# Attention and two MLPs on one core: where the softmax is normalised, and how the queries are cut for the product with v

### What is the reference?

```python
# q, k, v: (4, 8, 576, 64); f: (4, 8, 576)
scores = np.matmul(q, k.transpose(0, 1, 3, 2)) / np.sqrt(D)
cum = np.cumsum(np.log(np.clip(f, 0.0001, 1.0)), axis=-1)
scores = np.where(causal, -1e9, scores + cum[..., :, None] - cum[..., None, :])
attn = np.exp(scores - np.max(scores, axis=-1, keepdims=True))
attn = attn / (np.sum(attn, axis=-1, keepdims=True) + 1e-09)
attn_out = np.matmul(attn, v)
x = attn_out.transpose(0, 2, 1, 3).reshape(B * S, H * D)    # 2304 x 512
h = x @ w_in                                                # 2304 x 2048
x = np.maximum(0.01 * h, h) @ w_out                         # 2304 x 512
# second MLP: x @ w2_in (1024 wide), softmax-weighted, layer norm, @ w2_out
```

### What was edited?

The inverse sums no longer pass through ScalarE and TensorE. VectorE turns them in blocks of 32x32, SyncE stores them to DRAM (four transfers a pair), and loads them back later, spread over 64 rows a head, for one chunk of the MLP at a time, into the buffer that will hold the low part of that chunk. VectorE adds the two halves of the output straight into xT, unnormalised, and GpSimd multiplies a chunk of xT by the loaded rows before it is split for the MLP. That split now stands at tiles 10 to 13 of the chunk before, where it stood at 4 to 7. The product with v is cut into 256 and 320 queries.

```diff
+            def put_rinv(hp):
+                sp.wait_ge(rinv_turned, hp + 1)
+                for a_ in range(QUADS):
+                    sp.dma_start(rinv_dram[bass.ds(hp, 1), :, 32 * a_:32 * a_ + 32].rearrange("h c q -> (h c) q"),
+                                 rinv_t[32 * a_:32 * a_ + 16, :]).then_inc(rinv_out, 16)
+            def load_rows(cn):
+                p = cn % 2
+                last_batch = chunk_parts(cn)[-1][0]
+                sp.wait_ge(rinv_out, 16 * QUADS * PPB * (last_batch + 1))
+                if cn >= 2:
+                    sp.wait_ge(h_ready, NF * (cn - 1))
+                for b, s0, s1, at in chunk_parts(cn):
+                    for hh in range(2):
+                        rows = rinv_dram[PPB * b:PPB * b + PPB, 8 * hh:8 * hh + QB, :].rearrange("k i q -> k (i q)")[:, s0:s1]
+                        sp.dma_start(f32(xl[p][D * hh:D * hh + D, :, at:at + s1 - s0]),
+                                     rows.unsqueeze(0).to_broadcast([D, KD, s1 - s0])).then_inc(rows_in, 16)
...
             def pair(hp):                                   # SyncE
                 for hh in range(2):
                     if not (known and 2 * hp + hh + 3 >= HEADS):
                         load_qk(hp + 1 + hh, 1 - hh, False)
-                    if not (known and hp == PAIRS - 1):
-                        load_v(hp + 1, hh, False)
-                        load_decay(hp + 1, hh, False)
+                    if hh == 0 and not (known and hp == 0):
+                        put_rinv(hp - 1)
+                    load_v(hp + 1, hh, False)
+                    load_decay(hp + 1, hh, False)
...
+            load_rows(0)
             pair(PAIRS - 2)
+            put_rinv(PAIRS - 2)
...
+            put_rinv(PAIRS - 1)
+            for n in range(WIN_AHEAD, WIN_AHEAD + 2):
+                load_win(n)
+            load_rows(1)
             for n in range(2, NF):
                 load_wout(n)
                 if n + WIN_AHEAD < NF:
                     load_win(n + WIN_AHEAD)
+
+            for cn in range(2, CHUNKS):
+                load_rows(cn)
...
+            def normalise(cn):                              # GpSimd
+                cols = slice(cn * CH, cn * CH + CH)
+                pool.wait_ge(rows_in, rows_loaded(cn))
+                pool.wait_ge(o_done, 4 * PPB * (chunk_parts(cn)[-1][0] + 1))
+                for k in range(KD):
+                    nc.gpsimd.tensor_tensor(xT[:, k, cols], xT[:, k, cols], f32(xl[cn % 2][:, k, :]), ALU.mult
+                                            ).then_inc(x_norm, 1)
...
             def pair(hp):                                   # GpSimd
                 for hh in range(2):
                     split_v(hp, hh, known and hp == 0)
+                    if known and hp == PAIRS - 2 and hh == 1:
+                        normalise(0)
                     if known and hp == PAIRS - 1 and hh == 0:
                         first_chunk()
                     if not (known and hp == PAIRS - 1):
                         split_qk(hp + 1, hh, False)
...
+            for cn in range(1, CHUNKS):                     # behind the 16 splits of w_in
+                normalise(cn)
...
             def chunk_hi(cn, p, k):                         # ScalarE
+                act.wait_ge(x_norm, KD * cn + k + 1)
                 nc.scalar.activation(xh[p][:, k, :], xT[:, k, bass.ds(cn * CH, CH)], ACT.Copy).then_inc(xs_hi, 1)
-            def spread_rinv(hp):
-                ...
-                nc.scalar.activation(rinv_wide[:], rinv[:, :, 0:QB].rearrange("p h i -> p i h").unsqueeze(3).to_broadcast(
-                    [P, QB, 2, D]), ACT.Copy).then_inc(rinv_spread, 1)
...
-                    if 4 <= n < 4 + KD and not last:
-                        chunk_hi(cn + 1, 1 - p, n - 4)
+                    if 10 <= n < 10 + KD and not last:
+                        chunk_hi(cn + 1, 1 - p, n - 10)
...
             def combine(hp, hh, half):                      # VectorE
-                nc.vector.tensor_tensor(o_pair[D * hh:D * hh + D, cols], bank[0:D, 6 + half, 0:HALF], o_low[:, cols],
+                q0, q1 = PV_COLS[half]                      # ((0, 256), (256, 576))
+                nc.vector.tensor_tensor(xflat[D * hh:D * hh + D, bass.ds(offset(hp) + q0, q1 - q0)],
+                                        bank[0:D, 6 + half, 0:q1 - q0], o_low[:, q0:q1],
                                         ALU.add).then_inc(o_done, 1)
...
             def reciprocal(hp):
-                nc.vector.reciprocal(rinv[:, :, 0:QB], sums_e[:, :, 0:QB]).then_inc(rinv_done, 1)
+                nc.vector.reciprocal(rinv_by_head, sums_e[:, :, 0:QB]).then_inc(rinv_done, 1)
+                dve.wait_ge(rinv_done, hp + 1)
+                if not (isinstance(hp, int) and hp == 0):
+                    dve.wait_ge(rinv_out, 16 * QUADS * hp)
+                nc.vector.transpose(rinv_t[:], rinv[:]).then_inc(rinv_turned, 1)
-            def normalise(hp, pair_offset, row):
-                dve.wait_ge(rinv_row, hp + 1)
-                dve.wait_ge(o_done, 4 * hp + 4)
-                nc.vector.tensor_tensor(xflat[:, bass.ds(pair_offset, S)], row, o_pair[:], ALU.mult
-                                        ).then_inc(x_done, 1)
...
-            def turn_rinv(hp, row):                         # TensorE
-                pe.wait_ge(rinv_spread, hp + 1)
-                for i in range(QB):
-                    ...
-                    turned_rinv = nc.tensor.transpose(row[:, P * i:P * i + rows], ...)
-            WEIGHED = (((0, 0), (0, 1)), ((0, 2),), ((1, 0), (1, 1)), ((1, 2),), ((1, 3), (1, 4)))
+            WEIGHED = (((0, 0), (0, 1)), (), ((1, 0), (1, 1)), ((1, 2),), ((1, 3), (1, 4)))
...
-                    if k == 6 and not first:
-                        pe.wait_ge(sc_read, STEPS * hp + STEPS - 1)
-                        turn_rinv(hp - 1, rinv_rows)
-                    if k == STEPS - 1 and not first and not last:
-                        pe.wait_ge(x_done, hp)
```

More of the change, by code:

```diff
@@ L60, in mlp_attention_kernel @@
     cum_dram = nc.dram_tensor("cum_scratch", [HEADS, S], F32, kind="Internal").ap()
+    rinv_dram = nc.dram_tensor("rinv_scratch", [PAIRS, 16, P], F32, kind="Internal").ap()
     y_dram = [nc.dram_tensor(f"y_scratch{p}", [P, FF2], F32, kind="Internal").ap() for p in range(2)]
@@ L104, in mlp_attention_kernel @@
         wout_raw = [place(f"wout_raw{p}", [P, 512], F32) for p in range(2)]
+        rinv = place("rinv", [P, 32], F32)
+        rinv_t = place("rinv_t", [P, 32], F32)
         late = top[0]
@@ L128, in mlp_attention_kernel @@
         o_low = place("o_low", [D, S], F32, a)
-        o_pair = place("o_pair", [P, S], F32, a)
         negmax = place("negmax", [P, 16], F32, a)
@@ L132, in mlp_attention_kernel @@
         sums_e = place("sums_e", [P, 2, 8], F32, a)
-        rinv = place("rinv", [P, 2, 8], F32, a)
-        rinv_wide = place("rinv_wide", [P, QB, 2, D], F32, a)
+        rinv_by_head = rinv[:, 0:16].rearrange("p (h i) -> p h i", h=2)[:, :, 0:QB]
         assert a[0] <= top[0]
@@ L209, in mlp_attention_kernel @@
         rinv_done = sem("rinv_done")
-        rinv_spread = sem("rinv_spread")
-        rinv_row = sem("rinv_row")
-        x_done = sem("x_done")
+        rinv_init = sem("rinv_init")
+        rinv_turned = sem("rinv_turned")
+        rinv_out = sem("rinv_out")
+        rows_in = sem("rows_in")
+        x_norm = sem("x_norm")
         win_dma = [sem(f"win_dma{p}") for p in range(2)]
@@ L278, in score_column, with chunk_parts, rows_loaded @@
             return 256 if k == 1 else 0
-        row_bank, row_column = score_bank(0), P
-        assert score_bank(1) == row_bank + 1 and row_column + S <= 512 + score_column(1)
-        rinv_rows = bank[:, row_bank:row_bank + 2, :].rearrange("p a b -> p (a b)")[:, row_column:row_column + S]
         FIRST_COLS = ((0, 2 * P), (2 * P, S))
-        last_rows = bank[:, 4:6, :].rearrange("p a b -> p (a b)")[:, 0:S]
+        def chunk_parts(cn):
+            parts, t = [], cn * CH
+            while t < cn * CH + CH:
+                b = t // S
+                end = min(cn * CH + CH, b * S + S)
+                parts.append((b, t - b * S, end - b * S, t - cn * CH))
+                t = end
+            return parts
+        def rows_loaded(cn):
+            return 16 * 2 * sum(len(chunk_parts(c)) for c in range(cn + 1))
+        PV_COLS = ((0, 2 * P), (2 * P, S))
         def turned_view(k, i):
@@ L325, in tile_bank_pair @@
             return bank[:, b:b + 2, :]
-        assert NF % 4 == 0 and hidden_bank(NF - 4) == tile_banks(0)[0] and row_bank == hidden_bank(2)
+        assert NF % 4 == 0 and hidden_bank(NF - 4) == tile_banks(0)[0]
         @block.sync
@@ L398, in _ @@
             WIN_AHEAD = 4
-            for n in range(WIN_AHEAD + 2):
+            for n in range(WIN_AHEAD):
                 load_win(n)
@@ L498, in split_v @@
                                         ).then_inc(v_lo, 1)
+            def normalise(cn):
[5 more added lines that the diff above has]
```

(74 more changed lines are left out.)

### Where does the old version spend its time?

How to read it: one execution, slowest core, us unless ns; L and a number is a source line. 1 busy time by engine, 2 the same in 40 slices (tenths; PEclk the granted TensorE clock), 3 DMA queues, 4 the chain that set the end, 5 groups by cost and what they waited for, 6 DMA issues and landing times.

```text
span 832.4 us, 15279 instructions
## 1 busy us (share of the span) xinstructions
PE 818.5 (98%) x4796; PEld 748.3 (90%) x4796; DVE 538.2 (65%) x1223; ACT 382.3 (46%) x869; POOL 263.8 (32%) x280
## 2 busy tenths in 40 slices
PE   6999999999999999999999999999999999999998
PEld 4888888888899999999999999999998888888886
DVE  6788888889879844344344434434446888888882
ACT  6898989899812111111111111111115566665643
POOL 4887878787865200000000000000355311111100
PEclk9999999999999999999999999999999999999999
DMA  7656666666244300000000000000140333433441
GB/s 173 151 149 157 152 161 152 154 152 155 82 127 132 96 26 1 1 1 1 1 1 1 1 1 1 1 1 1 38 139 26 127 115 127 138 135 122 137 139 51
DMA packets 57354, 69.19 MB, mean 83 GB/s; under 512 B 23456, under 2 KB 40480, under 8 KB 57312
## 3 DMA queue, kind: packets, MB, share of 16 engines
q1 hardware_dynamic: 57312, 68.62, 29.8%
HBM read 54.89 MB, written 13.71 MB: 82 GB/s over the span
## 4 chain that ended last, share of the span: by engine, by line
PE 94%; ACT 1%; DMA 1%; POOL 1%; issue 1%; DVE 1%; SPq 0%; DVEq 0%; ACTq 0%; POOLq 0%
PE bank L1102 24%; PE bank L1161 16%; PE bank L1202 10%; PE bank L1165 8%; PE bank L1082 8%; PE bank L1224 8%; PE bank L1047 6%; PE bank L1034 4%; PE bank L1030 4%; PE bank L1227 4%; PE bank L1058 1%; PE bank L1033 1%; DMA qk_raw<-in_qkT 1%; POOL w2outl L557 1%; DMA cum_scratch<-gate_cum 1%
## 5 line engine op out<-in xcount | busy, mean ns | idle before, releaser
L666 ACT ACTIVATE slope_h<-bank 128x384 f32<-128x384 f32 x96 | 47.2, 492 | 323.1 <-PE bank L1102 276.7
L909 DVE TENSOR_TENSOR g<-bank,slope_h 128x384 f32<-128x384 f32 x96 | 53.4, 556 | 192.1 <-ACT slope_h L666 192.1
L1102 PE MATMUL bank<-xh,winh 128*128 128x384 f32 x384 | 128.6, 335 | 0.0
L1161 PE MATMUL bank<-gh,wouth 128*128 128x384 f32 x384 | 128.4, 334 | 0.0
L1161 PE MATMUL bank<-gh,woutl 128*128 128x384 f32 x384 | 128.3, 334 | 0.0
L1102 PE MATMUL bank<-xl,winh 128*128 128x384 f32 x384 | 128.3, 334 | 0.0
L1102 PE MATMUL bank<-xh,winl 128*128 128x384 f32 x384 | 128.3, 334 | 0.0
L531 POOL TENSOR_SCALAR w2inh<-win_raw 128x512 fp32r<-128x512 f32 x8 | 5.3, 662 | 317.3 <-PE bank L1102 315.2
L595 ACT ACTIVATE sc<-sc,negmax 128x128 f32<-128x128 f32 (+4 forms) x160 | 96.1, 601 | 10.8 <-DVE negmax L810 9.6
L810 DVE CUSTOM_DVE_ANT_0 sc<-bank,dec 128x128 f32<-128x128 f32 (+4 forms) x160 | 86.1, 538 | 20.2 <-PE bank L1047 10.9
L816 DVE TENSOR_TENSOR ptl<-bank,pth 128x128 fp32r<-128x128 f32 (+4 forms) x160 | 76.9, 480 | 11.8 <-ACT pth L604 10.8
(11 more groups left out here) (111 smaller groups left out, 1757.0 us busy)
## 6 DMA issues: line engine op xcount, KB each, us to landing
qk_raw<-in_qkT SPq DMA_DIRECT2D x64, 288.0 KB, 4.4
dec<-cum_scratch SPq DMA_DIRECT2D x31, 288.0 KB, 3.4
y_scratch<-yq SPq DMA_DIRECT2D x17, 512.0 KB, 2.6
yT<-y_scratch SPq DMA_DIRECT2D x68, 128.0 KB, 2.8
win_raw<-in_w_in SPq DMA_DIRECT2D x24, 256.0 KB, 3.1
wout_raw<-in_w_out SPq DMA_DIRECT2D x18, 256.0 KB, 2.7
out_x<-o_t SPq DMA_DIRECT2D x18, 256.0 KB, 2.9
v_raw<-in_v SPq DMA_DIRECT2D x32, 128.0 KB, 3.1
```

What stands on the lines that cost most here:

```text
L1102: last = mm(o, w[:, n, k, :], x[:, k, :], start=(m == 0), stop=(m == len(passes) - 1))
L1161: mm(bank[:, 4 + k, 0:CH], w[:, n, P * k:P * k + P], gh[n % 2][:], start=(n == 0 and w is wouth), stop=False)
```

### How fast was the old version?

| | |
|---|---|
| median of 3 runs | 831.73 us (831.35 to 833.82) |
| the profiled execution | 834.19 us, its span 832.4 us |
| TensorE matmul busy | 818.5 us, 98% |
| TensorE weight load busy | 748.3 us, 90% |
| VectorE busy | 538.2 us, 65% |
| ScalarE busy | 382.3 us, 46% |
| GpSimd busy | 263.8 us, 32% |
| TensorE in the chain that ended last | 94% |

### Faster or slower?

New time over old: 1.0055, so slower.

The changed kernel takes 836.5 us (median of 4 runs, 835.92 to 837.65) against 831.95 us for the kernel before (831.35 to 833.82): a ratio of 1.0055 with a 95% interval of 1.0043 to 1.0067. It is slower by about half a per cent, where 14.7 us less were forecast (817.0 for 831.7).

What follows compares the result with a forecast made beforehand. The prediction took TensorE to set the pace in the attention: 831.7 us less 15.8 us of removed TensorE work plus 1.5 us of stalls gave 817.4. It predicted 817.0 us, with 80% between 813.5 and 823.

Steps and rivals of the forecast that it cites:

- The forecast's sum: Whole kernel: 831.7 less 15.8 off TensorE plus 1.5 for losses around the first chunk, giving 817.4 us.
- the 15.8 forecast: TensorE in the attention: 10.4 us from the inverse sums' transposes plus 5.4 us from the 32-column block's matmuls.
- the 1.0 forecast: Attention, each pair of heads: from 13.5 us to 12.5 us.
- what leaves TensorE shortens the kernel: Attention: TensorE, busy 17.87 of 18.00 us, sets the pace; work removed there shortens the kernel if other engines keep up.
- The two matmuls of the 32-column block: Product with v: 0.22 us a head in the trace, taken as 0.17 us over 32 heads, 5.4 us saved.
- The five transposes of the inverse sums: TensorE in the attention: they hold the chain 0.65 us a pair, 16 pairs, so 10.4 us saved.
- the forecast's 12.5 us: Attention: expected length of a pair after the change, with ScalarE's work at 11.6 us in it.
- the way to a slower kernel: SyncE's queue: stores delay loads, TensorE waits 1.5 us in 15 pairs, chunk 0 stall doubled: about 840 us; slower 0.05.
- GpSimd's four products ahead of the split of q and k: Last pair but one: products of about 1.0 us each precede a split TensorE needs; 1 to 2 us lost including chunk 1.
- The later chunks lost nothing: MLP chunks after the first: GpSimd's products were expected to cost nothing there.
- ScalarE and VectorE would have room: Attention: ScalarE loses 0.73 us a pair, VectorE 0.76 us for a small transpose; ScalarE's 11.6 us fits in 12.5.

### Why was the prediction wrong?

**The main cause.** The changed kernel takes 836.5 us for 831.95, 4.6 us more, where 14.7 less were forecast. Two things were wrong. First, moving the inverse sums by transfers costs 9.9 us by the ratios (9.2 by the medians: with stores, row loads and GpSimd's products left out the kernel took 827.26 us, ratio 0.9936 to the kernel before, for 1.0055). The forecast's sum had 1.5 us for it. Second, what the change takes off TensorE brought only 5.3 us of the 15.8 forecast: a pair of heads in the middle of the attention went from 13.50 to 13.18 us, 0.32 us for the 1.0 forecast, and in its place TensorE waited 0.58 us a pair for an addition of VectorE (6.2 us in 22 waits from 60 to 200 us). 9.9 less 5.3 is the 4.6 us by which the kernel is slower.

**The step "what leaves TensorE shortens the kernel" failed.** The forecast took from TensorE's busy time (17.87 of 18.00 us) and from a chain that runs through TensorE alone that TensorE was the limit with room around it. Both were read rightly and mean less than was made of them. Each head's second product waits for VectorE's addition, and in the kernel before the addition ended 0.14 to 0.15 us before that product started, in all 22 cases between 60 and 200 us. This is the distance seen in the changed kernel, where the trace calls it a wait. TensorE was full and released by VectorE at the same moment: nothing was to spare. Of two paths of equal length the chain shows only one. The Trainium skill, "Perfetto Trace Analysis", section Identifying the Most-Contended Engine, says that the busy share of matmuls is no good measure of how close a kernel is to the peak that TensorE allows; it names the share of the peak arithmetic that is reached (MFU) and the busy share of the weight loads in its place. This trace agrees for the weight loads: here they were busy 15.17 of 18.00 us, where the matmuls had 17.87, and in the first MLP, where TensorE does run without a break, 18.00 of 18.00.

**Where a piece of work stands decides what it is worth.** The circle is: the second product, other work, the scores of a new head's first block, then over VectorE (decay, addition) to the next second product.

- The two matmuls of the 32-column block, 0.22 us a head, which the cut at 256 removes, stood between that block of scores and the product, beside VectorE's path. They were priced at 5.4 us and were worth nothing. Worse, the addition of 320 columns takes 0.48 to 0.49 us for 0.45, and the four products with 320 columns hold the chain 0.82 us for 0.78. The cut alone on the kernel before took a pair from 13.50 to 13.67 us and the kernel up 0.24%; undone on the changed kernel it took a pair from 13.18 to 13.00 and the kernel down by 2.2 us. Two runs from opposite sides give the same 0.17 to 0.18 us.
- The five transposes of the inverse sums, 0.65 us a pair, stood ahead of the block, inside the circle. They were priced at 0.65 and gave 0.50 (13.50 to 13.00 us with the old cut); in that run TensorE waited 0.25 us a pair for the addition, which can hold the rest.
- With VectorE's addition put ahead of the decay block the wait went, the pair fell from 13.18 to 12.92 us and the kernel by 5.0 us, of which the steady pairs make about 3. That shows the cause. It also shows the next limit: the forecast's 12.5 us was not reached. TensorE then waited 0.21 us a pair for VectorE's low parts of the turned blocks; the other 0.2 us is open.

**The stores in SyncE's queue.** SyncE issues the transfers, one after the other. The forecast named the stores ahead of the loads as the way to a slower kernel, but as 1.5 us in each pair, and put nothing for them into its sum. The steady pairs did not feel it at all: 13.18 us with and without the transport. In them the four stores took 1.94 us of the queue, or 1.89. The loss came twice, and large. The second pair took 17.36 us: the decay's load went out at 32.88 us, behind stores that took 3.00 us to issue, and TensorE stood still for 3.20 us. The chain of the changed kernel there:

```profile
28.21 1.48 SPq L387
...
32.88 4.13 DMA dec<-cum_scratch
...
37.71 0.47 DVE xT L874
38.17 0.14 issue
38.31 0.82 PE bank L1106 x4
```

With the loads of v and of the decay ahead of the stores this pair took 13.78 us, and the kernel 2.7 us less. Each store moves 16 rows of 128 bytes, 2 KB. The Trainium skill, "DMA: Bandwidth & Descriptors", section Rules for kernel authors, says that transfers under 64 KB are mostly overhead. The trace agrees: the four stores, 8 KB in all, took 3.00 us of SyncE's queue here and 3.70 us at 202.56, and the one load of 288 KB behind them 0.39 us. Why they took longer to issue in these two pairs than in the others is not known, and it does not always happen: with the old cut on the changed kernel the stores of the second pair took 1.95 us. There the decay's load still went out at 33.15 us, but TensorE stood still for 1.52 us only, its clock did not fall behind that, and the pair took 14.67 us. So the size of this loss differs from run to run.

**The last pair but one.** It took 16.55 us. The forecast had GpSimd's four products ahead of the split of q and k there, with 1 to 2 us lost in all with the first chunk. Three things meet at that place: the stores in front of the decay's load, the rows of the first chunk travelling beside it (with the loads first the decay still took 7.19 us to land, for a median of 3.5), and GpSimd's products: with the loads first and VectorE's addition first the decay is no longer on the chain there, and these products are, for 3.85 us. Behind the stores TensorE stood still for 2.29 us. Without the transport the pair took 13.18 us. How much each would cost by itself was not separated.

**Smaller terms.** Stalls drag the clock along: behind each of the two TensorE was granted half clock for 3.4 us, and four transposes took 0.85 us on the chain where they take 0.44. In the first chunk TensorE waited once, 0.76 us, for VectorE. The later chunks lost nothing, as forecast; from the last reciprocal on the changed kernel is 0.3 us behind. That ScalarE and VectorE would have room was right as a sum and beside the point, since not their sum but one addition in VectorE's order decided.

### What carries over to other kernels?

Before pricing work off a full engine, look at what it will meet next: for each wait that the code has, compare the end of the releasing instruction with the start of the released one. If the distance is the same short one at which real waits are released, here 0.15 us at every turn, there is no slack, and work between the two is free while work ahead of the releaser's input is not. When a small transfer is added to a queue that also prefetches, put it behind the prefetches of its turn, and look at the first and last turns of the loop by themselves: the steady ones can be untouched while these pay everything.

### What did the runs show of the hardware?

- Issuing four stores of 2 KB each took SyncE's queue 1.74 to 1.94 us in 14 of the 16 pairs and 3.00 and 3.70 us in the two long ones: the same transfers, up to twice the issue time.
- TensorE's second product of a head started 0.14 to 0.16 us after VectorE's addition had ended, in all 22 cases between 60 and 200 us, in the kernel before and in the changed one.
- A stall of TensorE of 3.20 us and one of 2.29 us were each followed by 3.4 us at half clock in the changed kernel.
- GpSimd's product of 128x384 with both inputs in float32 took 1.10 us on average in the changed kernel; four in a row took 3.88 us with both orders changed.
